# Index columns written by GpSimd, and gathers that do not wait for scatters

**Profiler page.** One profiled execution on the slowest core, in us unless ns is written; L12 is line 12 of the kernel. 1 busy time (PEld: TensorE's weight loads), 2 busy tenths in 40 slices (PEclk: granted clock), 3 DMA queues, 4 the chain that ended last, 5 costly groups with the idle time before them and its releaser, 6 DMA issues.

```text
span 517.4 us, 8988 instructions
## 1 busy us (share of the span) xinstructions
PE 467.4 (90%) x2735; PEld 403.6 (78%) x2739; DVE 383.6 (74%) x612; ACT 310.9 (60%) x516; POOL 93.0 (18%) x87
## 2 busy tenths in 40 slices
PE   7999999996869999987899992969999998999992
PEld 3999999996547888876788881548887887888882
DVE  7777677875758888865687861668998897889970
ACT  1331233332147888875788860069898887998970
POOL 4000000000021233221323420012131211221220
PEclk8765666775779999999999997879999999999997
DMA  8488668841644110666310001666777667101000
GB/s 286 94 241 256 201 165 244 236 150 50 240 153 139 39 38 20 207 226 235 141 46 31 27 31 25 236 213 229 258 264 235 227 242 265 36 15 44 25 15 4
DMA packets 38498, 75.40 MB, mean 146 GB/s; under 512 B 7076, under 2 KB 26622, under 8 KB 38480
## 3 DMA queue, kind: packets, MB, share of 16 engines
q1 hardware_dynamic: 32832, 65.58, 40.0%
q0 software_dynamic: 4096, 9.55, 5.4%
q10 hardware_dynamic: 1552, 0.05, 0.2%
HBM read 70.02 MB, written 8.31 MB: 151 GB/s over the span
## 4 chain that ended last, share of the span: by engine, by line
PE 61%; DMA 21%; DVE 7%; issue 6%; ACT 1%; DVEq 1%; ACTq 1%; SPq 0%; POOLq 0%; POOL 0%
PE bank L780 13%; PE bank L746 11%; DMA xrow<-x_rows,gidx 9%; PE bank L785 7%; PE bank L662 6%; PE bank L757 5%; DMA x_rows<-yrow,sidx 4%; PE bank L764 4%; PE bank L667 4%; DMA out_dram<-yrow,sidx 4%; PE bank L624 2%; PE bank L649 2%; PE bank L644 2%; DMA w1s<-in_moe_w_dram 2%; PE bank L719 1%
## 5 line engine op out<-in xcount | busy, mean ns | idle before, releaser
L1100 DVE TENSOR_TENSOR w_parts<-w1s,w_parts 128x1536 fp32r<-128x1536 f32 x60 | 105.3, 1757 | 28.0 <-ACT w_parts L528 26.9
L1108 DVE TENSOR_TENSOR w_parts<-w2s,w_parts 128x768 fp32r<-128x768 f32 x120 | 107.6, 953 | 4.2 <-ACT w_parts L535 4.2
L746 PE MATMUL bank<-w_parts,xT_hi 128*128 128x512 f32 x360 | 99.6, 407 | 2.8 <-ACT xT_hi L542 2.8
L528 ACT ACTIVATE w_parts<-w1s 128x1536 fp32r x60 | 88.7, 1481 | 22.1 <-SPq L327 13.2
L535 ACT ACTIVATE w_parts<-w2s 128x768 fp32r x120 | 94.6, 837 | 5.0 <-PE bank L785 3.1
L780 PE MATMUL bank<-w_parts,hT_hi 128*128 128x384 f32 x480 | 96.1, 341 | 0.5
L402 POOL DMA_INDIRECT xrow<-x_rows,gidx x34 | 44.4, 1305 | 280.7 <-DVE gidx L1090 154.4
L780 PEld LDWEIGHTS bank<-w_parts,hT_hi 128*128 128x128 f32 x480 | 82.5, 188 | 5.8 <-issue 5.8
L746 PEld LDWEIGHTS bank<-w_parts,xT_hi 128*128 128x128 f32 x360 | 68.7, 196 | 16.0 <-issue 2.5
L785 PE MATMUL bank<-w_parts,hT_lo 128*128 128x384 f32 x240 | 52.1, 338 | 2.4 <-DVE hT_lo L1145 2.2
L757 PE MATMUL bank<-w_parts,xT_lo 128*128 128x512 f32 x180 | 53.5, 406 | 0.0
(11 more groups left out here) (137 smaller groups left out, 511.9 us busy)
## 6 DMA issues: line engine op xcount, KB each, us to landing
w1s<-in_moe_w_dram SPq DMA_DIRECT2D x16, 1536.0 KB, 6.8
w2s<-in_moe_w_dram SPq DMA_DIRECT2D x16, 1536.0 KB, 7.4
rkt<-in_rk_dram SPq DMA_DIRECT2D x12, 288.0 KB
vt<-in_v_dram SPq DMA_DIRECT2D x8, 336.0 KB, 3.3
vT<-in_vT_dram SPq DMA_DIRECT2D x8, 288.0 KB, 9.5
x_rows<-out_pair SPq DMA_DIRECT2D x4, 576.0 KB, 4.3
wt<-in_w_dram SPq DMA_DIRECT2D x12, 146.4 KB
rkt<-in_rk_dram SPq DMA_DIRECT2D x2, 768.0 KB
```

What stands on the lines that cost most here:

```text
L528: nc.scalar.activation(w1c[:, HI, :, cols], w1s[:, bass.ds(s, 1), :, cols].rearrange("p a k n -> p (a k) n"), ACT.Copy).then_inc(w1_hi[m], 1)
L746: nc.tensor.matmul(h_ps[f][:], xT[HI][:, q, :], w1c[:, z, q, cols], start=(q == 0 and z == HI), stop=False)
L1100: nc.vector.tensor_tensor(w1c[:, LO, :, cols], w1s[:, bass.ds(s, 1), :, cols].rearrange("p a k n -> p (a k) n"), w1c[:, HI, :, cols].bitca ...
L1108: nc.vector.tensor_tensor(w2c[:, LO, ks, :].rearrange("p k n -> p (k n)"), w2s[:, bass.ds(s, 1), ks, :].rearrange("p a k n -> p (a k n)"), ...
```

**Old kernel.**

| quantity | before |
|---|---|
| time, median of 3 runs | 517.59 us (517.03 to 521.12) |
| profiled execution, time (its span) | 517.4 us |
| PE busy | 467.4 us (90%) |
| DVE busy | 383.6 us (74%) |
| ACT busy | 310.9 us (60%) |
| GpSimd (POOL) busy | 93.0 us (18%) |
| gathers (line 402) | 34, 44.4 us busy, mean 1305 ns |
| scatters of layer 0 (line 414) | 14 recorded, 26.7 us busy, mean 1905 ns |
| chain of waits, by engine | PE 61%, DMA 21%, DVE 7%, issue 6% |
| of it: gathers / scatters to `x_rows` / scatters to the output | 9% / 4% / 4% |

**Reference program.**

```python
def _moe_ref(x, modality_id, w_gate, modality_bias, w1, w2):
    logits = x @ w_gate + modality_bias[modality_id]
    e_idx = np.argmax(logits, axis=1)
    ...
    for e in range(E):                      # E = 8, D = 384, F = 1024
        mask = e_idx == e
        h = np.maximum(x[mask] @ w1[e], 0.0)
        out[mask] = gate_w[mask, None] * (h @ w2[e])
    return out

def reference(**kwargs):
    attn_out = _attn_ref(**attn_kwargs)
    x = np.ascontiguousarray(attn_out.transpose(0, 2, 1, 3)).reshape(B * S, H * D)
    x = _moe_ref(x=x, **moe_kwargs)
    return _moe2_ref(x=x, **moe2_kwargs)    # the same without the bias, at most `capacity` rows per expert
```

**Patch.** GpSimd itself copies the index columns out of `tok`: `gidx` once the previous gather has landed and PE has transposed its rows, `sidx` once the previous scatter has landed. Each copy signals a semaphore (`gidx_set`, `sidx_set`) on which GpSimd waits before it issues the transfer. DVE's copies and the waits in front of them are gone. GpSimd no longer waits behind a scatter for its landing; the wait stands in front of the next write of `sidx`, and between the two it may issue a gather. ACT waits for `sidx_set` instead of `y_freed` before it writes `yrow`. In layer 1 the order is now scatter b, then gather b+3 in the following turn of the loop, as before, without the landing between them.

```diff
--- before.py
+++ after.py
@@ -202,8 +202,9 @@
         w_loaded = [sem(f"w_loaded{s}") for s in range(NSLOT)]
         w_first = sem("w_first")
         experts_in = sem("experts_in")
-        gidx_ready = [sem(f"gidx_ready{m}") for m in range(2)]
-        sidx_ready = [sem(f"sidx_ready{m}") for m in range(2)]
+        tok_ready = [sem(f"tok_ready{m}") for m in range(2)]
+        gidx_set = [sem(f"gidx_set{m}") for m in range(2)]
+        sidx_set = [sem(f"sidx_set{m}") for m in range(2)]
         x_in = [sem(f"x_in{m}") for m in range(2)]
         rows_in = sem("rows_in")
         xt_filled = [sem(f"xt_filled{m}") for m in range(2)]
@@ -226,7 +227,6 @@
         yt_ready = sem("yt_ready")
         lg2_filled = sem("lg2_filled")
         lg2_ready = sem("lg2_ready")
-        y_freed = [sem(f"y_freed{m}") for m in range(2)]
 
         w1_v = [z.rearrange("e (k p) f -> e p k f", p=P) for z in (w1_a, w1_b)]
         w2_v = [z.rearrange("e (k p) n -> e p k n", p=P) for z in (w2_a, w2_b)]
@@ -379,7 +379,6 @@
 
             for m in range(2):
                 pool.sem_inc(y_ready[m], 1)
-                pool.sem_inc(y_freed[m], 1)
                 pool.sem_inc(w2_lo[m], W2C)
 
             zero = pool.alloc_register("nought")
@@ -394,55 +393,65 @@
                 pool.wait_ge(ctl_ready[m], 1)
                 blocks = pool.value_load(ctl[m][0:1, CUM, E:E + 1], min_val=2, max_val=NBLK + 1)
                 count = pool.value_load(ctl[m][0:1, CUM, E + 1:E + 2], min_val=1, max_val=NBLK)
+                last = pool.value_load(ctl[m][0:1, CUM, E + 2:E + 3], min_val=1, max_val=NBLK - 1)
                 src, dst = x_dram[m], (x_dram[1] if m == 0 else out)
                 wide = src.shape[1]
 
-                def gather():
+                def gather(column, n):
+
+                    nc.gpsimd.tensor_copy(gidx[:], column).then_inc(gidx_set[m], 1)
+                    pool.wait_ge(gidx_set[m], n + 1)
                     hold()
                     pool.indirect_dma_start(xrow[:, 0:wide], None, src[:, :],
                                             bass.IndirectOffsetOnAxis(ap=gidx[:, 0:1], axis=0),
                                             bounds_check=bound, oob_is_err=False).then_inc(x_in[m], 16)
 
-                def scatter(n):
-
-                    pool.wait_ge(sidx_ready[m], n)
+                def next_gather(b):
+
+                    pool.wait_ge(x_in[m], 16 * b + 32)
+                    pool.wait_ge(xt_filled[m], b + 2)
+                    gather(tok[:, bass.ds(b + 2, 1)], b + 2)
+
+                def scatter(b, first=False):
+
+                    if not first:
+                        pool.wait_ge(y_stored[m], 16 * b)
+                    nc.gpsimd.tensor_copy(sidx[:], tok[:, 0:1] if first else tok[:, bass.ds(b, 1)]
+                                          ).then_inc(sidx_set[m], 1)
+                    pool.wait_ge(sidx_set[m], b + 1)
                     if m == 0:
-                        pool.wait_ge(lg2_ready, n)
+                        pool.wait_ge(lg2_ready, b + 1)
                     else:
-                        pool.wait_ge(y_ready[m], n + 1)
+                        pool.wait_ge(y_ready[m], b + 2)
                     hold()
                     pool.indirect_dma_start(dst[:, :], bass.IndirectOffsetOnAxis(ap=sidx[:, 0:1], axis=0),
                                             yrow[:, 0:dst.shape[1]], None, bounds_check=bound,
                                             oob_is_err=False).then_inc(y_stored[m], 16)
-                    pool.wait_ge(y_stored[m], 16 * n)
-                    pool.sem_inc(y_freed[m], 1)
 
                 if m == 0:
                     pool.wait_ge(x_stored, 16 * (NG // 2))
-                pool.wait_ge(gidx_ready[m], 1)
-                gather()
-
-                pool.wait_ge(gidx_ready[m], 2)
+                pool.wait_ge(tok_ready[m], 1)
+                gather(tok[:, 0:1], 0)
+
+                pool.wait_ge(x_in[m], 16)
                 pool.wait_ge(xt_filled[m], 1)
-                gather()
-
-                late = 1 - m
-                if late:
-                    pool.wait_ge(gidx_ready[m], 3)
-                    pool.wait_ge(xt_filled[m], 2)
-                    gather()
-                with pool.Fori(late, blocks - 1) as b:
-                    if late:
+                gather(tok[:, 1:2], 1)
+
+                next_gather(0)
+                if m == 0:
+                    scatter(0, first=True)
+                    next_gather(1)
+                    with pool.Fori(1, last) as b:
                         scatter(b)
-
-                    pool.wait_ge(gidx_ready[m], b + 3)
-                    pool.wait_ge(xt_filled[m], b + 2)
-                    gather()
-                    if not late:
-                        scatter(b + 1)
-                if late:
-                    scatter(count)
-
+                        next_gather(b + 1)
+                    scatter(last)
+                else:
+                    scatter(0, first=True)
+                    with pool.Fori(1, count) as b:
+                        next_gather(b)
+                        scatter(b)
+
+                pool.wait_ge(y_stored[m], 16 * count)
                 pool.wait_ge(x_in[m], 16 * blocks + 16)
                 pool.sem_inc(rows_in, 1)
 
@@ -503,8 +512,8 @@
             for m in range(2):
                 if m == 1:
 
-                    blocks0 = act.value_load(ctl[0][0:1, CUM, E:E + 1], min_val=2, max_val=NBLK + 1)
-                    act.wait_ge(y_freed[0], blocks0)
+                    count0 = act.value_load(ctl[0][0:1, CUM, E + 1:E + 2], min_val=1, max_val=NBLK)
+                    act.wait_ge(y_stored[0], 16 * count0)
                     act.dma_start(lg[:, :, :], x_dram[1].rearrange("(t p) n -> p t n", p=P)[:, :, DM:DL]
                                   ).then_inc(lg2_loaded, 16)
                 act.wait_ge(exp_in[m], 1)
@@ -578,7 +587,7 @@
                         w2_high(s, range(W2C // 2))
                     act.wait_ge(y_filled[m], b + 1)
 
-                    act.wait_ge(y_freed[m], b + 1)
+                    act.wait_ge(sidx_set[m], b + 1)
                     nc.scalar.activation(yrow[:, 0:DM], y_ps[:, 0:DM], ACT.Copy,
                                          scale=gates[:, bass.ds(b, 1)]).then_inc(y_ready[m], 1)
                     if more:
@@ -1086,8 +1095,7 @@
 
                 step(nc.vector.tensor_scalar(tokf[:], tab_ps[:, 0:NTAB], -float(NOBODY), float(NOBODY), ALU.mult, ALU.add))
                 step(nc.vector.tensor_tensor(tokf[:], tab_ps[:, NTAB:2 * NTAB], tokf[:], ALU.add))
-                step(nc.vector.tensor_copy(tok[:], tokf[:]))
-                nc.vector.tensor_copy(gidx[:], tok[:, 0:1]).then_inc(gidx_ready[m], 1)
+                nc.vector.tensor_copy(tok[:], tokf[:]).then_inc(tok_ready[m], 1)
 
                 def slot_of(b):
 
@@ -1120,8 +1128,6 @@
                 s = slot_of(0)
                 w1_low(s, 0, 0)
                 w1_low(s, 0, 1)
-                dve.wait_ge(x_in[m], 16)
-                nc.vector.tensor_copy(gidx[:], tok[:, 1:2]).then_inc(gidx_ready[m], 1)
                 x_low(1)
                 w2_low(s, 0)
 
@@ -1133,9 +1139,6 @@
                 def block_of(b, tail, more):
                     if more:
                         s = slot_of(b + 1)
-
-                    dve.wait_ge(x_in[m], 16 * b + 32)
-                    nc.vector.tensor_copy(gidx[:], tok[:, bass.ds(b + 2, 1)]).then_inc(gidx_ready[m], 1)
                     if tail:
                         logits_row(b)
                     if more:
@@ -1149,12 +1152,7 @@
                         w1_low(s, b + 1, 1)
                     x_low(b + 2)
 
-                    if m == 0 and more:
-                        w2_low(s, b + 1)
-
-                    dve.wait_ge(y_freed[m], b + 1)
-                    nc.vector.tensor_copy(sidx[:], tok[:, bass.ds(b, 1)]).then_inc(sidx_ready[m], 1)
-                    if m == 1 and more:
+                    if more:
                         w2_low(s, b + 1)
 
                 if m == 0:
```

**Predicted.** PE was taken to bound both expert layers, losing time there only to late gathers; 6.0 plus 2.2 us gained, less 1.2 us of costs, gave about 7 us net (1.35%): 510.7 us, range 507.5 to 515.5 us.

**Outcome.** Run time went down by 2.9%.

Over 20 runs each, the kernel before took 519.90 us (median, 510.23 to 527.68) and the changed one 507.94 us (495.81 to 513.50). The ratio of the runs that nothing disturbed, only three of the changed kernel's 20, is 0.9714, with a 95% interval of 0.9632 to 0.9796: 2.9% faster, where the forecast was about 1.35%. The medians are of all runs, so their quotient, 0.977, which would mean 2.3%, is not this ratio.

The account below looks back on a forecast made before the run.

Parts of the forecast that it names:

- scatter and gather stood one behind the other: While weights stream in, a scatter lands 6.17 us after its start; only then the gather starts, landing 6.26 us later.
- gathers landed just behind PE's demand: Expert layers, kernel before: each gather lands just after PE wants its rows; in layer 0 the stall is about a microsecond.
- the gather would go out right after PE's transposition: Layer 1: gather starts near 401.5 instead of 404.31 us, about 1.3 us after the transposition ends, landing before PE's wish.
- The two gains that the forecast named: Expert layers: 6.0 us of PE's waits for gathers and 2.2 us of its waits for hT_lo, 8.2 us together.
- the sum: Both expert layers: 8.2 us of gains less 1.2 us of costs, net about 7 us or 1.35%.
- 6.0 us of PE's waits for gathers from 197 us on: PE waits 9.1 us for gathers; 3.10 at layer 1's first gather stay, the remaining 6.0 are gained.
- 2.2 us for hT_lo: DVE, no longer held by the landing ahead of its index copy, gives back PE's 2.2 us wait.
- 1.2 us of new costs: First gather of each layer, its copy moved to GpSimd, and ACT's wait for yrow: estimated loss 1.2 us.
- ACT's wait of 4.0 us for a landed scatter: ACT's wait for yrow, 4.0 us in two places, now holds a GpSimd copy too; counted among the 1.2 us costs.
- The strongest way to the other side: Gathers delay scatters' landings, yrow frees late: 0.3 us in each of 30 blocks, 526 us; slower by over 1%: 0.07.

**Why the prediction was wrong: a closed loop priced by two of its waits.**

**The main cause.** The change made the kernel 2.9% faster (ratio 0.9714, 0.9632 to 0.9796; medians 519.90 and 507.94 us), where 1.35% was forecast. In layer 0 of the kernel before, scatter, its landing, the next gather, its landing and the work that DVE had placed behind its wait for that gather formed a closed loop. While weights streamed in, its two slowest turns took 14.0 and 14.5 us, against 10.96 us of PE work. In layer 1 the gathers came late behind the scatters' landings. The change opened both. From the first to the last transposition of gathered rows, the stretch that holds all blocks, the kernel before took 354.8 us and the changed one 341.1 us: 13.7 us, of which 7.5 in four blocks of layer 0, 4.2 in six blocks of layer 1, and 2.1 at the layers' starts. A second trace of the kernel before gives 8.1, 4.1 and 0.9.

**What was right.** That scatter and gather stood one behind the other, that gathers landed just behind PE's demand, and that the gather would go out right after PE's transposition: in layer 1 it starts 2.4 us behind the transposition's start, where about 1.8 was assumed, and PE waits for none inside a layer any more except 0.4 us in the second block (0.5 and 1.1 in two other traces). The two gains that the forecast named are there: in the ten slow blocks PE had waited 6.1 us for gathers and 2.3 us for the low part of the hidden values, and both are gone.

**The step that failed** is the sum: 6.0 us of PE's waits for gathers from 197 us on plus 2.2 us for hT_lo (the low part of the hidden values, made by DVE), less 1.2 us of new costs, about 7 us in all, where the stretch got 13.7 us shorter. It took two of PE's named waits for the price of the delay. What it lacked, from the two profiled executions:

- PE's waits on `yrow`, 1.6 us in layer 0's slow blocks. ACT's wait of 4.0 us for a landed scatter was entered as a cost that would grow. It was part of the same loop: it is gone, and PE's waits on `yrow` fell from 2.4 to 0.8 us.
- 1.7 us of the slow blocks' 11.7 us that no wait of PE names.
- 2.1 us at the starts, 0.9 by the second trace of the kernel before. When nothing but DVE's waits for the gathers is put into the changed kernel, two of these four periods grow by 0.9 us together: there the waits stand ahead of work of DVE on which PE depends. What the rest is stays open.
- The 1.2 us for new costs had no event behind it. Copies on GpSimd do cost time there (its busy time rises from 93.0 to 125.1 us), but off the critical path.

That these losses hang on the loop is shown by opening it at one place. DVE stood 3.7 us in a wait for the late gather, ahead of the logits copy that released the scatter. With that copy moved ahead of the wait, and nothing else changed, the four slow blocks of layer 0 lost 1.1 instead of 7.5 us in the one trace there is, and the stretch was 347.0 us instead of 354.8. The times of that kernel show no gain (ratio 1.001, 0.996 to 1.006), so for this half of the loop the trace alone speaks.

**Which part of the change did it.** Either link, once opened, recovers most. With the landing wait moved behind the next gather and all DVE copies kept, the stretch was 345.9 us (8.9 of the 13.7). With the landing wait kept, DVE freed and the order on GpSimd right, it was 344.5 us (10.4 of the 13.7). The parts overlap and don't add up. The move of the copies to GpSimd is no gain in itself: with it, but each scatter's landing again awaited at once, the kernel was slower than before (ratio 1.021, 1.013 to 1.030; stretch 356.6 us), because `sidx`, on which ACT waits to write `yrow`, then came behind a landing, a copy and a gather's issue.

**Why the loop was slow.** With the weight loads of the later experts cut to a third of w1 and an eighth of w2, the kernel before has no slow block, and the stretches of the two kernels are 321.9 and 320.1 us. It is the traffic that stretched scatter and gather to about 6 us each: with the light loads none of the scatters takes more than 4.3 us to land and none of the gathers more than 4.9. The page "DMA: Bandwidth & Descriptors" of the Trainium skill says, in its section on queues, rings and completion order, that each DMA engine alternates between its queues a packet at a time; by that rule a row waits behind a packet of weights, and the times fit it (5.9 to 6.4 us under about 240 GB/s), though no run here varied the packets.

**The strongest way to the other side**, that gathers in flight would delay scatters and so `yrow`, did not show in the three traces of the changed kernel. A neighbour has such a case: with DVE's waits for gathers put back, a scatter took 8.06 us to land beside a gather and a weight load, 2.54 of them its own issue on GpSimd, and its block 13.22 us. Which of the two delayed it is not shown.

**What stays open.** Why such late landings fell on the three variants that kept DVE waits or copies (four slow blocks in three traces) and on none of the three traces of the changed kernel is not settled. GpSimd's issue of a scatter of layer 0 was longer in them (median 2.3 to 2.5 us, against 1.03 in the changed kernel), as shown below; that this made the landings late was not tried. By itself it makes no slow block: with light weight loads the kernel before has a median of 2.29 us and no slow block. And 5.5 of the 19.4 us between the two profiled spans are the attention stage's own spread.

**What to carry to other kernels.**

When a transfer comes late, don't price it by the waits that name it alone: follow what stands behind the wait in each engine's program order, and ask whether that leads back to the transfer. If it closes, compare the loop's time with a block's time; the excess of the slow blocks over the undisturbed ones is the prize. Put a wait next to its own use, behind everything that doesn't need it, and when copies move to another engine, place first the one on which others wait.

**What the runs showed of the hardware.**

A subtraction on DVE that reads two SBUF operands holds GpSimd up. In the changed kernel GpSimd's copy of 128 integers takes 0.18 us alone and up to 1.68 us beside such a subtraction. In the next rows, of layer 1, the copy starts 0.26 us behind that subtraction and ends within 0.05 us of it (347.41 + 1.55 = 348.96, 347.15 + 1.76 = 348.91):

```profile
347.15 1.76 DVE L1108 TENSOR_TENSOR w_parts<-w1s,w_parts 128x1536 fp32r<-128x1536 f32 x1 [0.43 <-ACT w_parts L537]
347.41 1.55 POOL L419 COPY sidx<-tok 128x1 int32 x1
```

The issue of a scatter shows the same, and who starts first decides. In the changed kernel it begins 0.02 us ahead of DVE and takes 1.04 us:

```profile
237.11 1.04 POOL L427 DMA_INDIRECT x_rows<-yrow,sidx  x1 [5.04 <-DVE yrow L1137]
237.13 1.77 DVE L1108 TENSOR_TENSOR w_parts<-w1s,w_parts 128x1536 fp32r<-128x1536 f32 x1 [0.90 <-ACT w_parts L537]
```

With DVE's waits for gathers put back it begins 0.13 us behind and takes 2.54 us; it ends 0.91 us behind the subtraction (246.63 - 245.72):

```profile
243.96 1.76 DVE L1108 TENSOR_TENSOR w_parts<-w1s,w_parts 128x1536 fp32r<-128x1536 f32 x1 [0.75 <-ACT w_parts L537]
244.09 2.54 POOL L427 DMA_INDIRECT x_rows<-yrow,sidx  x1 [5.18 <-DVE yrow L1138]
```

The page "SBUF — State Buffer" of the Trainium skill states it in "Who interferes with whom": a DVE instruction with two SBUF inputs contends with a GpSimd instruction that reads SBUF, and issue order decides who blocks. The traces agree as far as GpSimd goes: it is held where DVE started first, and not where it started first itself. They don't show DVE held in the second case: the subtraction takes 1.75 to 1.79 us all 60 times in the changed kernel.

GpSimd also paid 0.78 us between its own copy and the issue that waits for it, in nearly every turn of the changed kernel (25.8 us in 33 waits).
